# Attention: rounding of q, k and phi on ACT instead of Pool, and a head's coefficients over three DVE steps

## What was changed

The roundings of q, k and phi (qH, kH, phiH) are ACT activations in place of Pool copies; Pool keeps the subtractions. On ACT, for the next pair, the scaling of k and qH come in step 0, kH in step 1, phi's two activations in steps 2 and 3 (before: 1 and 2), phiH in step 6. On DVE the three operations that make a head's coefficients (denominators, inverses, product with the gates) run in three steps, g % 5 = 0, 1 and 2, where all three ran at g % 5 = 0.

```diff
@@ -113,6 +113,7 @@
         phi_exp = sem("phi_exp")
         phi_ready = sem("phi_ready")
         split_chain = sem("split_chain")
+        qk_high = sem("qk_high")
         phi_high = sem("phi_high")
         qk_split = sem("qk_split")
         v_split = sem("v_split")
@@ -237,15 +238,9 @@
             pool.wait_ge(pads_ready, PADS)
 
             def split_qk(n):
-                pool.wait_ge(qk_loaded, 32 * (n + 1))
-                if n > 0:
-                    pool.wait_ge(qk_stacked, 16 * QK_STACKS * n)
-                pool.tensor_copy(qH[:, :], q_raw[:, :]).then_inc(split_chain, 1)
-                pool.wait_ge(k_scaled, n + 1)
-                pool.tensor_copy(kH[:, :], k_raw[:, :]).then_inc(split_chain, 1)
-                pool.wait_ge(split_chain, 6 * n + 1)
+                pool.wait_ge(qk_high, 2 * n + 1)
                 pool.tensor_tensor(qL[:, :], q_raw[:, :], qH[:, :].bitcast(F32), ALU.subtract).then_inc(split_chain, 1)
-                pool.wait_ge(split_chain, 6 * n + 2)
+                pool.wait_ge(qk_high, 2 * n + 2)
                 pool.tensor_tensor(kL[:, :], k_raw[:, :], kH[:, :].bitcast(F32), ALU.subtract).then_inc(qk_split, 1)
 
             def split_v(n):
@@ -255,20 +250,16 @@
                 vo, mo = v_hl[n % 2], mz_hl[n % 2]
                 pool.tensor_copy(vo[:, :, :, 0, 0:D], v_raw[:, :, :, :]).then_inc(split_chain, 1)
                 pool.tensor_copy(mo[:, :, 0, :], mz_raw[:, :, :]).then_inc(split_chain, 1)
-                pool.wait_ge(split_chain, 6 * n + 5)
+                pool.wait_ge(split_chain, 4 * n + 3)
                 pool.tensor_tensor(mo[:, :, 1, :], mz_raw[:, :, :], mo[:, :, 0, :].bitcast(F32), ALU.subtract
                                    ).then_inc(split_chain, 1)
-                pool.wait_ge(split_chain, 6 * n + 6)
+                pool.wait_ge(split_chain, 4 * n + 4)
                 pool.tensor_tensor(vo[:, :, :, 1, 0:D].rearrange("p t a c -> p (t a) c"),
                                    v_raw[:, :, :, :].rearrange("p t a c -> p (t a) c"),
                                    vo[:, :, :, 0, 0:D].bitcast(F32).rearrange("p t a c -> p (t a) c"),
                                    ALU.subtract).then_inc(v_split, 1)
 
             def split_phi(n):
-                pool.wait_ge(phi_ready, n + 1)
-                if n > 0:
-                    pool.wait_ge(phi_stacked, 16 * PHI_STACKS * n)
-                pool.tensor_copy(phiH[:, :], phi_e[:, :]).then_inc(phi_high, 1)
                 pool.wait_ge(phi_high, n + 1)
                 pool.tensor_tensor(phiL[:, :], phi_e[:, :], phiH[:, :].bitcast(F32), ALU.subtract
                                    ).then_inc(phi_split, 1)
@@ -388,6 +379,21 @@
                 act.wait_ge(qk_loaded, 32 * (n + 1))
                 act.activation(k_raw[:, :], k_raw[:, :], ACT.Copy, scale=D ** -0.5).then_inc(k_scaled, 1)
 
+            def high_q(n):
+                if n > 0:
+                    act.wait_ge(qk_stacked, 16 * QK_STACKS * n)
+                act.activation(qH[:, :], q_raw[:, :], ACT.Copy).then_inc(qk_high, 1)
+
+            def high_k(n):
+                act.wait_ge(k_scaled, n + 1)
+                act.activation(kH[:, :], k_raw[:, :], ACT.Copy).then_inc(qk_high, 1)
+
+            def high_phi(n):
+                act.wait_ge(phi_ready, n + 1)
+                if n > 0:
+                    act.wait_ge(phi_stacked, 16 * PHI_STACKS * n)
+                act.activation(phiH[:, :], phi_e[:, :], ACT.Copy).then_inc(phi_high, 1)
+
             def phi_negative(n):
                 if n > 0:
                     act.wait_ge(phi_split, n)
@@ -425,8 +431,11 @@
 
             act.wait_ge(pads_ready, PADS)
             scale_k(0)
+            high_q(0)
+            high_k(0)
             phi_negative(0)
             phi_exponent(0)
+            high_phi(0)
             for g in range(STEPS + 2):
                 if g < STEPS:
                     exponent(g)
@@ -436,10 +445,15 @@
                 if n + 1 < PAIRS:
                     if g % (2 * NT) == 0:
                         scale_k(n + 1)
+                        high_q(n + 1)
                     if g % (2 * NT) == 1:
+                        high_k(n + 1)
+                    if g % (2 * NT) == 2:
                         phi_negative(n + 1)
-                    if g % (2 * NT) == 2:
+                    if g % (2 * NT) == 3:
                         phi_exponent(n + 1)
+                    if g % (2 * NT) == 6:
+                        high_phi(n + 1)
                 if g % (2 * NT) == 5 and gv_chunk(n) is not None:
                     high_gv(gv_chunk(n))
 
@@ -503,29 +517,32 @@
                                       "p (m x) -> p m x", m=2)[:, :, 0:2 * DV].rearrange("p m (t c) -> p m c t", t=2),
                                   AX.X, ALU.add).then_inc(o_ready, 1)
 
-            def coefficients(h):
-                a = h % 2
+            def denominators(h):
                 dve.wait_ge(o_ready, NT * (h + 1))
-                dve.tensor_tensor(den[:, :, :], o_sb[a][:, :, D::DV],
+                dve.tensor_tensor(den[:, :, :], o_sb[h % 2][:, :, D::DV],
                                   bass.AP(eps, 0, [[2, P], [0, NT], [1, 2]]), ALU.add).then_inc(fin_chain, 1)
+
+            def inverses(h):
                 dve.wait_ge(fin_chain, 2 * h + 1)
                 dve.reciprocal(rden[:, :, :], den[:, :, :]).then_inc(fin_chain, 1)
+
+            def coefficients(h):
                 dve.wait_ge(fin_chain, 2 * h + 2)
                 if h >= 2:
                     dve.wait_ge(parts_done, 2 * (h - 1))
-                dve.tensor_tensor(coef[a][:, :, :], rden[:, :, :], gates[:, h:h + 1, :].to_broadcast([P, NT, 2]),
-                                  ALU.mult).then_inc(coef_ready, 1)
+                dve.tensor_tensor(coef[h % 2][:, :, :], rden[:, :, :],
+                                  gates[:, h:h + 1, :].to_broadcast([P, NT, 2]), ALU.mult).then_inc(coef_ready, 1)
 
             phi_sum(0)
-            for g in range(STEPS + 6):
+            for g in range(STEPS + 8):
                 if g < STEPS:
                     row_max(g)
                 if 0 <= g - 3 < STEPS:
                     low_probs(g - 3)
                 if 0 <= g - 5 < STEPS:
                     gather_out(g - 5)
-                if g >= 10 and g % NT == 0:
-                    coefficients(g // NT - 2)
+                if g >= 10 and g % NT < 3:
+                    (denominators, inverses, coefficients)[g % NT](g // NT - 2)
                 if g % (2 * NT) == 4 and g // (2 * NT) + 1 < PAIRS:
                     phi_sum(g // (2 * NT) + 1)
```

## The program it belongs to

```python
def _attn_ref(q, k, v, M_prev, z_prev, beta):       # B, H, S, D = 4, 8, 576, 64
    scores = np.matmul(q, k.transpose(0, 1, 3, 2)) / np.sqrt(D)
    ...                                             # causal mask, minus the row's maximum
    a = np.exp(scores); a /= a.sum(-1, keepdims=True) + 1e-09
    local = np.matmul(a, v)
    q_p = phi(q)                                    # x + 1 where x > 0, else exp(x)
    mem_ret = np.einsum('bhsd,bhde->bhse', q_p, M_prev)
    mem_norm = np.einsum('bhsd,bhd->bhs', q_p, z_prev)[..., None] + 1e-06
    g = 1.0 / (1.0 + np.exp(-beta))[None, :, None, None]
    return g * mem_ret / mem_norm + (1 - g) * local
```

## The kernel as it stood

| | |
|---|---|
| time, median of 3 | 1230.4 us (1229.49 to 1233.67) |
| the profiled execution | 1231.23 us, span 1229.3 us |
| busy: TensorE, DVE, ACT, Pool | 90%, 46%, 35%, 42% of the span |
| in 100 to 300 us, of 200 us: TensorE, DVE, ACT, Pool | 175.6, 156.5, 121.8, 167.0 us busy |
| share of DMA in 100 to 200 us, 200 to 300 us | 0.86, 0.88 |

### One profiled run, no edit

How to read it: one execution, slowest core, us unless ns; L and a number is a source line. 1 busy time by engine, 2 the same in 40 slices (tenths; PEclk the granted TensorE clock), 3 DMA queues, 4 the chain that set the end, 5 groups by cost and what they waited for, 6 DMA issues and landing times. The chain is left out here.

```text
span 1229.3 us, 19114 instructions
## 1 busy us (share of the span) xinstructions
PE 1106.5 (90%) x6132; PEld 924.4 (75%) x6132; DVE 570.4 (46%) x1233; ACT 425.7 (35%) x878; POOL 520.9 (42%) x571
## 2 busy tenths in 40 slices
PE   1888888989869999999999999999159999999996
PEld 1777777878758888888888888887148888888885
DVE  2687878777743333333333333333350426681410
ACT  2565666656432111111112112111133434343432
POOL 4688889887410000000100000000165768986752
PEclk9899999998989999999999999999569999999998
DMA  6778899886430010000000000003271335662100
GB/s 141 184 205 224 203 230 235 220 216 177 96 125 9 19 34 18 17 17 17 17 17 17 17 17 17 26 9 112 85 253 36 129 104 184 216 198 93 62 25 0
DMA packets 66956, 123.68 MB, mean 101 GB/s; under 512 B 9946, under 2 KB 21506, under 8 KB 66886
## 3 DMA queue, kind: packets, MB, share of 16 engines
q1 hardware_dynamic: 62278, 111.27, 32.1%
q0 software_dynamic: 4608, 11.51, 3.1%
HBM read 70.60 MB, written 16.23 MB: 71 GB/s over the span
## 5 line engine op out<-in xcount | busy, mean ns | idle before, releaser
L740 POOL DMA_INDIRECT idlist<-ids,pos x18 | 18.9, 1050 | 449.0 <-DVE pos L980 449.0
L925 DVE TENSOR_TENSOR gs<-pg,sig 128x512 f32<-128x512 f32 x54 | 37.3, 691 | 243.1 <-ACT sig L863 243.1
L367 PE MATMUL heads_out<-v_hl,pTH 128*128 128x208 f32 x480 | 125.8, 294 | 0.0
L369 PE MATMUL heads_out<-v_hl,pTL 128*128 128x208 f32 x480 | 119.8, 282 | 0.0
L1397 DVE CAST wH<-w_raw 128x1024 fp32r<-128x1024 f32 x56 | 49.0, 877 | 148.7 <-PE ph L1247 104.9
L863 ACT ACTIVATE sig<-pg 128x512 f32<-128x512 f32 x54 | 32.3, 598 | 247.1 <-PE pv L777 247.1
L346 PE MATMUL turned<-ident,probs 128*128 128x128 f32 (+1 forms) x480 | 76.6, 269 | 27.7 <-DVE pTL L492 26.5
L369 PEld LDWEIGHTS heads_out<-v_hl,pTL 128*128 128x128 f32 x480 | 95.7, 199 | 0.0
L1404 DVE TENSOR_TENSOR wL<-w_raw,wH 128x1024 fp32r<-128x1024 f32 x64 | 92.8, 1459 | 6.2 <-ACT wH L1325 6.2
L367 PEld LDWEIGHTS heads_out<-v_hl,pTH 128*128 128x128 f32 x480 | 95.6, 199 | 0.0
L1245 PE MATMUL ph<-wH,cxH 128*128 x200 | 82.4, 412 | 12.6 <-POOL cxL L1170 12.6
(11 more groups left out here) (187 smaller groups left out, 2878.5 us busy)
## 6 DMA issues: line engine op xcount, KB each, us to landing
w_raw<-w SPq DMA_DIRECT2D x64, 512.0 KB, 4.3
kH_st<-kH SPq DMA_DIRECT2D x64, 144.0 KB, 2.8
kL_st<-kL SPq DMA_DIRECT2D x64, 144.0 KB, 3.0
gv_raw<-gv_chunks SPq DMA_DIRECT2D x12, 512.0 KB, 5.6
v_raw<-v_pairs SPq DMA_DIRECT2D x16, 320.0 KB, 4.0
y_mid<-yr SPq DMA_DIRECT2D x18, 264.0 KB, 2.1
q_raw<-q_pairs SPq DMA_DIRECT2D x16, 288.0 KB, 3.7
k_raw<-k_pairs SPq DMA_DIRECT2D x16, 288.0 KB, 5.0
```

Source lines behind the costliest of these rows:

```text
L367: pe.matmul(out[:, 0:WIDE], pTH[g % 2][:, part], values, start=False, stop=False, skip_group_check=True)
L369: last = pe.matmul(out[:, 0:WIDE], pTL[g % 2][:, part], values, start=False, stop=(j == i), skip_group_check=True)
```

## Measured

Slower: a run takes 4.3% more time than it did.

The changed kernel takes 1284.53 us (1283.61 to 1285.32) against 1231.38 us (1229.49 to 1233.67): a ratio of 1.043, 95% interval [1.041, 1.045]. It is 53 us slower. The profiled execution took 1285.32 us, span 1283.6 us.

The account below looks back on a forecast made before the run. The prediction took a serial loop between attention pairs as the bound: −1.2 us on Pool, +3.5 for later coefficients, perhaps +0.7 on ACT, so +2.3 to +3.0 a pair over 11 to 12 pairs, +25 to +36: 1258 us, range 1238 to 1274.

Parts of the forecast that it names:

- The forecast's loop: Attention stage: coefficients, Pool's head finish, q and k splits, stacking transfers, next pair's scores, all in series; period 19.05 us.
- The loop is closed and nearly without slack, so what is added to it adds to the time: Attention pairs: the 19.05 us period is all in series; the change adds 2.3 to 3.0 us a pair.
- The rounding on ACT takes 1.2 us off Pool's part of the loop: Pool's split in attention: two casts of 0.67 us leave, so it shrinks from 4.04 to about 2.85 us.
- The coefficients come 3.5 us later, perhaps 4.2 with ACT's added work: DVE in attention: last coefficient step at about 203.5 instead of 199.97, +3.5 us; ACT's extra rounding may add 0.7.
- Ten pairs have no slack and four have some: 11 to 12 count: Attention: 14 pairs exposed, ten without slack, the others perhaps half; about 11 to 12 pairs, +25 to +36 us.
- Pool's kL takes 1.42 us: Pool's split of k in attention: the sum of +2.3 to +3.0 us a pair includes no lengthening of kL.
- what was left of DVE's work off the loop: DVE in attention: the phi cast and DVE's even load lie off the loop; no cost was given.
- The rival: DVE's coefficient burst paces the pairs; spreading it gives back about 0.5 us per 32 heads, 1214 us; faster: 0.10.

## Looking back

### Why the direction was right and the size was not

The main cause of the 53 us is a loop from one pair of heads to the next, made one leg longer. A pair's first scores wait for the stacked q and k; the transfers that stack them wait for Pool's kL; Pool works in its order and comes to q and k only when it has finished the even head of the pair before; and that needs the coefficients, which the change moves two steps later. Measured, the way from a pair's first scores to these coefficients grew from 2.43 to 7.35 us and the period of a pair from 19.63 to 23.47 us. With the coefficients put back into one step, and the rounding left on ACT, the kernel took 1209.9 us against 1233.2; with only the coefficients spread it took 1316.2; with the whole change but Pool splitting q and k before it finishes the head, 1215.2. The last shows that it is the order on Pool through which the late coefficients act.

The forecast had this loop and this direction, but 1258 us, at most 1274, where 1284.5 were measured. The loop was right; three terms of its sum were too small, one of them by what the clock does behind a wait, which the forecast left out. It let the coefficients come 3.5 to 4.2 us later, where 4.92 were measured: some 15 us over 14 pairs, counted from the middle. It counted 11 or 12 pairs where 14 paid: 6.6 us. And it charged nothing for a longer kL: 6 us. The forecast's loop, point by point:

- *The loop is closed and nearly without slack, so what is added to it adds to the time.* Right: the longer period of 14 pairs explains 53.8 of the 54.3 us between the two profiled spans.
- *The rounding on ACT takes 1.2 us off Pool's part of the loop.* Right: the way from the coefficients to qL fell from 3.62 to 2.40 us. Alone this part is a gain of 1.8% [1.5%, 2.2%].
- *The coefficients come 3.5 us later, perhaps 4.2 with ACT's added work.* This is the term that was too small: it measured 4.92 us. The forecast laid the steps of the kernel before end to end, all at a granted clock of 1.00. But in the longer loop TensorE waited 2.07 to 5.25 us at the start of 13 of 14 pairs, and behind these waits the clock of the stretch to the coefficients was 0.50 to 0.74. In eight pairs it was 0.50 to 0.55, and the stretch took 7.6 to 8.0 us. The one pair that kept 1.00, after a wait of 1.36 us, took 6.13, which is 3.7 more than 2.43 and within what was forecast. With extra matmuls put into the wait (3.3 us of them) the clock was 1.00 after it in ten pairs and the stretch took 5.52 us on average in these, and the kernel took 1272.5 in place of 1284.5 us. So the delay adds to itself: wait, lower clock, slower steps, later coefficients. The Trainium skill says of this clock in "TensorE: Matmul & The Clock Gate", Part 1, "What's actually happening": "the default state is throttled, and activity releases the throttle". The trace agrees in so far as the clock stood lower behind these 13 waits.
- *Ten pairs have no slack and four have some: 11 to 12 count.* Too few: TensorE waited for the stacked tiles at all 14. At the middle of the forecast's 2.3 to 3.0 us a pair, 14 in place of 11.5 is 6.6 us.
- *Pool's kL takes 1.42 us.* It took 1.92 to 2.50 us in nine of 14 pairs, in each of which it ran across DVE's sum for phi; in the five others, where the two met for less than 0.1 us or not at all, it took 1.41 to 1.42. The leg is 0.43 us longer on average. Before, that sum met Pool's cast of v in 12 of 14 pairs, and that cast is off the loop; in none did it run across kL. The forecast called what was left of DVE's work off the loop and did not ask what it would meet on Pool. The Trainium skill says in "SBUF — State Buffer", "Who interferes with whom", that a DVE instruction with two inputs in SBUF contends with a GpSimd instruction that reads SBUF; the sum reads two tiles there, and the trace agrees in the sense that kL grew only in such pairs.

Two timelines show the last point, the first of the kernel before, the second of the changed kernel:

```profile
204.97 1.42 POOL L249 TENSOR_TENSOR kL<-k_raw,kH 128x576 fp32r<-128x576 f32 x1
...
206.34 1.84 POOL L256 CAST v_hl<-v_raw 128x640 fp32r<-128x640 f32 x1
...
206.86 0.74 DVE L469 SCALAR_TENSOR_TENSOR phi_e<-q_raw,phi_e 128x576 f32<-128x576 f32 x1
```

```profile
170.64 2.40 POOL L244 TENSOR_TENSOR kL<-k_raw,kH 128x576 fp32r<-128x576 f32 x1
...
171.02 0.74 DVE L483 SCALAR_TENSOR_TENSOR phi_e<-q_raw,phi_e 128x576 f32<-128x576 f32 x1
```

Together: 4.92 − 1.22 + 0.43 − 0.30 (the transfers) = 3.83 us a pair, times 14, where the forecast had 2.3 to 3.0 times 11 or 12. The rival, that the burst of coefficients on DVE paces the pairs, so that spreading it gains, fell: with the coefficients spread and nothing else changed the kernel lost 83 us, and with the burst kept and the rounding on ACT it gained 23.

What stays open is how much of the 53 us is the clock's. From the stretch at 1.00 with the filled wait (56 matmuls) it would be 14 × (7.35 − 5.52) = 26 us, from the one pair of the changed kernel at 1.00 it would be 14 × (7.35 − 6.13) = 17 us, both estimates; the run with the filled wait gained 12 us, in a mean stretch of 6.02 us and with a last leg that was 0.65 us longer.

### What to carry to other kernels

Before an operation is moved later on an engine with time to spare, follow what waits for it through the engines that work in strict order: here three operations of a fifth of a microsecond sat in front of Pool's whole queue, and with it of the next pair's data. Where such a loop is closed, cut it by order (the work that the next stage needs first, the work that only ends the last stage after it): here that took the kernel from 1284.5 to 1215.2 us, while the coefficients left in one step gave 1209.9. When a change makes TensorE wait, look up the granted clock behind waits of that length and price the work there at it, as well as the wait. And ask what an operation that moves will now run across on its neighbours.

### What the runs showed of the hardware

TensorE ran at 1.00 until a wait of 4.51 us and at 0.50 for the 8 us behind it, though it was busy through them (7.99 of 8.00 us). Behind the five waits of 2.07 to 2.37 us in the changed kernel the clock of the stretch up to the coefficients was 0.50 to 0.74; behind eight waits of 0.30 to 1.28 us in the kernel before it was 1.00, and behind the one of 2.41 us there 0.83. The matmul that forms the attention's output took 315 ns on average, where it took 294 before.

Operations of DVE and Pool that read two SBUF tiles each held each other up, one way or the other. In the changed kernel Pool's kL (1.41 us alone) took up to 2.50 us across DVE's sum for phi. With Pool splitting q and k first it was DVE that was held: the product that makes the coefficients, 0.17 us long with the coefficients in one step, took 0.93 to 1.43 us in all 14 pairs, and each time it ended within 0.04 us of kL, across which it ran and which kept its 1.42 to 1.44 us.
